# A float32 Fourier-and-feed-forward kernel on one core: buffers in front of TensorE's streamed operands filled up to multiples of 128 bytes

## The chip, the core and the metric

The kernel runs on one core of one Trainium2 chip. The metric is device time in microseconds from the first to the last instruction of one execution, with the little that lies around it; "before" and "after" are medians over several executions.

## The reference

```python
def _attn_ref(x):                       # x: (4, 3008, 256) float32
    X = np.fft.fft(x, axis=1)
    X = np.fft.fft(X, axis=2)
    return X.real.astype(np.float32)

def _moe_ref(x, w_in, w_out):           # x: (12032, 256), w_in: (256, 2048), w_out: (2048, 256)
    h = x @ w_in
    g = h * (1.0 / (1.0 + np.exp(-h)))
    return (g @ w_out).astype(np.float32)
```

The real part of a two-dimensional Fourier transform of each of four batches goes through a two-layer network with a SiLU between the layers.

## The kernel before

**The work.** The Fourier transform over the 3008 positions is split into 47 times 64. The 47-point part writes its result to a scratch tensor in HBM (`a_scr`); the 64-point part reads it back (`a_in`) and leaves, for each batch, three tiles of columns. A tile holds the transformed tokens as columns: tile 0 has 482 columns, tiles 1 and 2 have 512 (`WIDTH`). Symmetry of the transform is used, so each tile has an even half (index 0) and an odd half (index 1), and the first layer's weights are folded beforehand into an even matrix `e` and an odd matrix `o`.

**Split products.** Every large product is made of three passes in the type fp32r, a float32 whose low bits are rounded off, which TensorE streams in one pass. A value is stored as a rounded part (`hi`) and the rest (`lo`), and `split_product` (L451) adds `w_hi*v_hi`, `w_lo*v_hi` and `w_hi*v_lo`. In each matmul the weight (`e_hi`, `e_lo`, `o_hi`, `o_lo`, `wo_hi`, `wo_lo`) is the stationary operand of 128 columns, and the tile's columns (`uv_hi`, `uv_lo`, `g_hi`, `g_lo`) are the operand that TensorE streams, 482 or 512 columns of 4 bytes in each partition.

**A unit.** The 2048 hidden features are 16 blocks of 128. A unit is one block of one tile: 3 x 16 x 4 = 192 units. In each, `layer1` (L456) makes 6 matmuls into the PSUM buffer `ring`, three that stream the even half `uv_hi[j][0]`, `uv_hi[j][0]`, `uv_lo[j][0]`, then three that stream the odd half `uv_hi[j][1]`, `uv_hi[j][1]`, `uv_lo[j][1]` (lines 452, 453, 454 both times). VectorE adds the middle column's term and forms sum and difference (L706 to L711), ScalarE applies SiLU twice (L606 to `g`, L608 to the rounded `g_hi`), GpSimd subtracts (L358, `g_lo`). `layer2` (L468) of the unit three places earlier (`LAG`) then makes 12 matmuls into `acc`, four times the three of lines 483 (`g_hi`), 485 (`g_hi`) and 489 (`g_lo`). So a unit is 18 large matmuls on TensorE. Of the 3456 in all, 128 x 18 = 2304 stream 512 columns and 64 x 18 = 1152 stream 482, of which 192 stream the even half of tile 0, 192 its odd half, and 768 `g_hi` or `g_lo`.

**Other matmuls** are in plain float32: the 47-point part (L429, L430 in the first batch, L414 later), the 64-point part (L447), the folding of the first layer's weights (L503) and small ones for the middle column (L518, L529).

**Order.** It is written out by hand, one stream of instructions for each engine, with a list of jobs (`schedule`, L63) that places the transforms of the next batch between units. Semaphores join the engines. Loads and stores are all issued by SyncE's queue.

**Where the buffers lie.** `sb(...)` (L99) takes SBUF in the order of the declarations (L106 to L149), each buffer behind the one before it, its size rounded up to a multiple of 32 bytes per partition. Buffers of an `early` stack give their place back. The weights come first, all at multiples of 128. From then on the odd sizes are `e_mid` (64 bytes), `um` (6024), and the buffers of tile 0 (482 x 4 = 1928, rounded up to 1952). Start of the buffers that TensorE streams, in bytes of a partition, and what is left over after division by 128:

```
buffer                      start, before   mod 128
uv_hi[0][0]  (even, 482)        144736         96
uv_hi[0][1]  (odd, 482)         146688          0
uv_lo[0][0]  (even, 482)        148640         32
uv_lo[0][1]  (odd, 482)         150592         64
uv_hi, uv_lo of tiles 1 and 2   152544 on      96   (all eight)
g_hi, g_lo (all six)            197600 on      96
xeo                             105920         64
xc0, xc1                        110016 on      64
win                             205792         96
dft64                            18816          0
weights e, o, wo (stationary)    19840 on       0   (all six)
```

The second half of a `g_hi` or `g_lo` buffer begins 2048 bytes on, with the same remainder.

Of the kernel before, what the change touches and what calls it, by code (L numbers as in the profile page):

```python
# [26 lines left out]
P = 128  # L27
BATCH, SEQ, DIM, FF = 4, 3008, 256, 2048
# [5 lines left out]
TILES = K1 // (2 * PAIRS)  # L34
ZERO_PAIR = ZERO_COLS + N2
WIDTH = [ZERO_PAIR + (PAIRS - 1) * P] + [PAIRS * P] * (TILES - 1)
START = [sum(WIDTH[:j]) for j in range(TILES)]
COLS = sum(WIDTH)
FB = FF // P
# [49 lines left out]
def build(nc, x, x_mid, w_in, w_out, dft47_t, mid47_t, dft64_t, fold_t, out):  # L89
    f32, f32r = mybir.dt.float32, mybir.dt.float32r  # L90
# [7 lines left out]
    with ExitStack() as ctx:  # L98
        def sb(name, shape, dt=f32, stack=ctx):  # L99
            return stack.enter_context(nc.sbuf_tensor(name, shape, dt))  # L100
# [7 lines left out]
        e_hi, e_lo = sb("e_hi", [P, FF], f32r), sb("e_lo", [P, FF], f32r)  # L108
        o_hi, o_lo = sb("o_hi", [P, FF], f32r), sb("o_lo", [P, FF], f32r)
        wo_hi, wo_lo = sb("wo_hi", [P, FB, DIM], f32r), sb("wo_lo", [P, FB, DIM], f32r)  # L110
        e_mid = sb("e_mid", [P, FB])

        xin = sb("xin", [ROWS0, XBUF, 4, 2, P])
        xs = sb("xs", [ROWS0, 2, 4, P])
        xeo = sb("xeo", [ROWS0, 2, 2, 2, P])
        with ExitStack() as early:
            fold = sb("fold", [P, 2, 2, P], stack=early)
            um = sb("um", [BATCH, COLS], stack=early)
            xm = sb("xm", [ROWS1, 2, BATCH, HALF], stack=early)
            xm_eo = sb("xm_eo", [ROWS1, 2, BATCH, HALF], stack=early)  # L120
            mid47 = sb("mid47", [ROWS1, 2, 2, K1 // 2], stack=early)
            am = sb("am", [P, BATCH, K1 // 2], stack=early)
# [1 line left out]
        a_out = sb("a_out", [ROWS1, 2, SLOTS // 2, 2, P])  # L124
        a_in = sb("a_in", [P, PAIRS, 2, P])

        u_mid = [sb(f"u_mid{j}", [P, WIDTH[j]]) for j in range(TILES)]
        uv_hi, uv_lo = [], []
        for j in range(TILES):
            with ExitStack() as early:  # L130
                if j == 1:
                    mid_row = sb("mid_row", [1, 4, 512], stack=early)
                if j == 2:
                    wout = sb("wout", [P, FB, DIM], stack=early)
            uv_hi.append([sb(f"uv_hi{j}{s}", [P, WIDTH[j]], f32r) for s in range(2)])
            uv_lo.append([sb(f"uv_lo{j}{s}", [P, WIDTH[j]], f32r) for s in range(2)])
        out_sb = sb("out_sb", [P, 4, 512])
        with ExitStack() as early:
            a_first = sb("a_first", [ROWS1, 2, SLOTS, DIM], stack=early)
# [734 lines left out]
```

## Time and profile before

| | us |
|---|---|
| median of 3 executions | 882.03 (881.65 to 882.26) |
| the profiled execution, its own time | 882.52 |
| its span, from the first to the last instruction | 880.7 |
| TensorE busy with matmuls in the span | 868.3 (99%) |
| GpSimd busy | 558.9 (63%) |
| VectorE, ScalarE busy | 435.5, 435.4 (49% each) |

A matmul's duration in the profile reaches from its start to a modelled end and overlaps its successor, so a row that says 394 ns does not mean that the next one begins 394 ns later; the timeline's starts say when that is.

### The profile page before, as it was taken

The page shows a single profiled execution, that of the slowest core. Times are in us where ns is not written, and L with a number is a line of the kernel's source. Part 1 is how long each engine was busy: PE and PEld are TensorE (multiplying, and loading weights), DVE is VectorE, ACT ScalarE, POOL GpSimd, SP SyncE. Part 2 cuts the span into 40 slices and gives each one's busy share as a digit, 9 for nine tenths or more (in the row PEclk, how much of TensorE's full clock was granted, in tenths as well). Part 3 has the DMA queues.
Part 4 walks back from the last instruction along what each step waited for, and adds up shares of the span by engine and source line. Part 5 has one row for each costly group of instructions (what it writes and reads, how often), then busy time and mean ns, then how long its engine had stood idle before and what let it go on. Part 6 is the DMA issues. An engine that isn't in the chain of part 4 may idle for free.

```text
span 880.7 us, 11289 instructions
## 1 busy us (share of the span) xinstructions
PE 868.3 (99%) x3912; PEld 705.4 (80%) x3912; DVE 435.5 (49%) x660; ACT 435.4 (49%) x474; POOL 558.9 (63%) x321
## 2 busy tenths in 40 slices
PE   6999999999999999999999999999999999999998
PEld 6578878778888887878888887877888888888886
DVE  5375544444554554445545544544545545445452
ACT  2474454454454455445455455455454455445443
POOL 1169878744657996955555997874556556555553
PEclk9999999999999999999999999999999999999999
DMA  9751130030014112021005212003000101000001
GB/s 270 209 144 45 37 93 1 16 104 25 1 55 124 36 34 77 1 60 60 25 0 138 60 36 89 4 0 120 25 1 33 52 0 46 1 1 23 25 1 48
DMA packets 27411, 46.66 MB, mean 53 GB/s; under 512 B 4901, under 2 KB 15881, under 8 KB 27365
## 3 DMA queue, kind: packets, MB, share of 16 engines
q1 hardware_dynamic: 27365, 46.01, 17.8%
q8 instruction: 34, 0.56, 0.3%
q14 instruction: 12, 0.09, 0.0%
HBM read 27.34 MB, written 18.66 MB: 52 GB/s over the span
## 4 chain that ended last, share of the span: by engine, by line
PE 96%; DVE 1%; issue 1%; DMA 0%; ACT 0%; DVEq 0%; ACTq 0%
PE acc L483 20%; PE acc L489 20%; PE acc L485 20%; PE ring L452 10%; PE ring L453 10%; PE ring L454 10%; PE ring L414 2%; PE ring L447 2%; PE acc L503 1%; PE ring L429 1%; PE ring L430 1%; DMA xin<-x_dev 0%; PE ring L529 0%; DVE wo_lo L691 0%; DVE base L706 0%
## 5 line engine op out<-in xcount | busy, mean ns | idle before, releaser
L358 POOL TENSOR_TENSOR g_lo<-g,g_hi 128x1024 fp32r<-128x1024 f32 (+1 forms) x192 | 454.4, 2367 | 285.4 <-ACT g_hi L608 285.4
L606 ACT ACTIVATE g<-h 128x1024 f32<-128x1024 f32 (+1 forms) x192 | 200.4, 1044 | 397.1 <-DVE h L711 396.9
L706 DVE SCALAR_TENSOR_TENSOR base<-u_mid,e_mid,ring 128x512 f32<-128x512 f32 (+1 forms) x192 | 141.3, 736 | 334.7 <-PE ring L454 331.8
L483 PE MATMUL acc<-g_hi,wo_hi 128*128 128x512 f32 (+1 forms) x768 | 301.6, 393 | 0.0
L485 PE MATMUL acc<-g_hi,wo_lo 128*128 128x512 f32 (+1 forms) x768 | 299.3, 390 | 0.0
L489 PE MATMUL acc<-g_lo,wo_hi 128*128 128x512 f32 (+1 forms) x768 | 299.2, 390 | 0.0
L608 ACT ACTIVATE g_hi<-h 128x1024 fp32r<-128x1024 f32 (+1 forms) x192 | 197.1, 1027 | 0.0
L489 PEld LDWEIGHTS acc<-g_lo,wo_hi 128*128 128x128 f32 x768 | 144.7, 188 | 32.4
L485 PEld LDWEIGHTS acc<-g_hi,wo_lo 128*128 128x128 f32 x768 | 144.7, 188 | 30.3
L483 PEld LDWEIGHTS acc<-g_hi,wo_hi 128*128 128x128 f32 x768 | 144.5, 188 | 30.5
L710 DVE TENSOR_TENSOR h<-base,ring 128x512 f32<-128x512 f32 (+1 forms) x192 | 130.1, 678 | 19.4
L711 DVE TENSOR_TENSOR h<-base,ring 128x512 f32<-128x512 f32 (+1 forms) x192 | 128.7, 670 | 0.0
L452 PE MATMUL ring<-uv_hi,e_hi 128*128 128x512 f32 (+1 forms) x192 | 83.1, 433 | 1.0 <-DVE h L711 0.8
L452 PE MATMUL ring<-uv_hi,o_hi 128*128 128x512 f32 (+1 forms) x192 | 75.2, 392 | 0.0
L454 PE MATMUL ring<-uv_lo,e_hi 128*128 128x512 f32 (+1 forms) x192 | 75.0, 390 | 0.0
L453 PE MATMUL ring<-uv_hi,e_lo 128*128 128x512 f32 (+1 forms) x192 | 74.8, 390 | 0.0
L453 PE MATMUL ring<-uv_hi,o_lo 128*128 128x512 f32 (+1 forms) x192 | 74.7, 389 | 0.0
L454 PE MATMUL ring<-uv_lo,o_hi 128*128 128x512 f32 (+1 forms) x192 | 74.5, 388 | 0.0
L452 PEld LDWEIGHTS ring<-uv_hi,e_hi 128*128 128x128 f32 x192 | 36.3, 189 | 11.7 <-issue 3.9
L691 DVE TENSOR_TENSOR uv_lo<-ring,uv_hi 128x512 fp32r<-128x512 f32 (+1 forms) x24 | 16.3, 681 | 57.1 <-ACT uv_hi L597 57.1
L453 PEld LDWEIGHTS ring<-uv_hi,e_lo 128*128 128x128 f32 x192 | 36.4, 190 | 9.4 <-issue 3.4
L454 PEld LDWEIGHTS ring<-uv_lo,o_hi 128*128 128x128 f32 x192 | 36.2, 188 | 8.0
(50 smaller groups left out, 472.0 us busy)
## 6 DMA issues: line engine op xcount, KB each, us to landing
xin<-x_dev SPq DMA_DIRECT2D x28, 384.0 KB, 4.9
out_t<-out_sb SPq DMA_DIRECT2D x32, 256.0 KB, 2.3
a_in<-a_scr SPq DMA_DIRECT2D x48, 128.0 KB, 2.4
a_scr<-a_out SPq DMA_DIRECT2D x12, 384.0 KB, 3.0
out_t<-out_sb SPq DMA_DIRECT2D x16, 241.0 KB, 3.4
win<-w_in SPq DMA_DIRECT2D x4, 512.0 KB, 6.2
wout<-w_out SPq DMA_DIRECT2D x2, 1024.0 KB, 7.5
u_mid<-mid_rows SPq DMA_DIRECT2D x8, 256.0 KB, 3.9
```

Source lines behind the costliest of these rows:

```text
L358: nc.gpsimd.tensor_tensor(g_lo[r % LAG][:, :, 0:WIDTH[j]], g[:, r % 2, :, 0:WIDTH[j]], g_hi[r % LAG][:, :, 0:WIDTH[j]].bitcast(f32), ALU.s ...
L452: nc.tensor.matmul(dst, w_hi, v_hi, start=start, stop=False)
L453: nc.tensor.matmul(dst, w_lo, v_hi, start=False, stop=False)
L454: return nc.tensor.matmul(dst, w_hi, v_lo, start=False, stop=stop)
L483: nc.tensor.matmul(acc[:, a, 0:WIDTH[j]], wo_hi[:, f, w], g_hi[r % LAG][:, s, 0:WIDTH[j]], start=f == 0, stop=False)
L485: nc.tensor.matmul(acc[:, a, 0:WIDTH[j]], wo_lo[:, f, w], g_hi[r % LAG][:, s, 0:WIDTH[j]], start=False, stop=False)
L489: last = nc.tensor.matmul(acc[:, a, 0:WIDTH[j]], wo_hi[:, f, w], g_lo[r % LAG][:, s, 0:WIDTH[j]], start=False, stop=f == FB - 1)
L606: nc.scalar.activation(g[:, r % 2, :, 0:WIDTH[j]], h[:, r % 2, :, 0:WIDTH[j]], ACT.Silu)
L608: nc.scalar.activation(g_hi[r % LAG][:, :, 0:WIDTH[j]], h[:, r % 2, :, 0:WIDTH[j]], ACT.Silu).then_inc(g_hi_ready, 1)
L706: nc.vector.scalar_tensor_tensor(base[:, r % 2, w], u_mid[j][:, :], e_mid[:, f:f + 1], ring[:, half, 0, w], ALU.mult, ALU.add).then_inc(ba ...
L710: nc.vector.tensor_tensor(h[:, r % 2, 0, w], base[:, r % 2, w], ring[:, half, 1, w], ALU.add)
L711: nc.vector.tensor_tensor(h[:, r % 2, 1, w], base[:, r % 2, w], ring[:, half, 1, w], ALU.subtract).then_inc(freed[half], 1)
```

## The change

No instruction is added, removed or moved on any engine. Only sizes of SBUF buffers change: `e_mid` takes 128 bytes instead of 64, `um` 6144 instead of 6024, and `u_mid`, `uv_hi`, `uv_lo` of tile 0 take 2048 bytes instead of 1928, of which the first 482 columns are used as before (for tiles 1 and 2 the slice is the whole buffer).

```diff
-        e_mid = sb("e_mid", [P, FB])
+        e_mid = sb("e_mid", [P, 2 * FB])[:, 0:FB]
...
-            um = sb("um", [BATCH, COLS], stack=early)
+            um = sb("um", [BATCH, COLS + 30], stack=early)
...
-        u_mid = [sb(f"u_mid{j}", [P, WIDTH[j]]) for j in range(TILES)]
+        u_mid = [sb(f"u_mid{j}", [P, 512])[:, 0:WIDTH[j]] for j in range(TILES)]
...
-            uv_hi.append([sb(f"uv_hi{j}{s}", [P, WIDTH[j]], f32r) for s in range(2)])
-            uv_lo.append([sb(f"uv_lo{j}{s}", [P, WIDTH[j]], f32r) for s in range(2)])
+            uv_hi.append([sb(f"uv_hi{j}{s}", [P, 512], f32r)[:, 0:WIDTH[j]] for s in range(2)])
+            uv_lo.append([sb(f"uv_lo{j}{s}", [P, 512], f32r)[:, 0:WIDTH[j]] for s in range(2)])
```

With that every buffer from `xin` on, but for one small one (`am`, 192 bytes, which is a stationary operand), starts at a multiple of 128: `uv_hi[0][0]` at 144896, `g_hi[0]` at 198144, `xeo` at 105984, `win` at 206336. The buffers of the weights stay where they were. The streamed buffers of the last tile lie 544 bytes further on, and the end of the last buffer moves by as much.

## Rows read from the trace of the kernel before

**Rows 1.** The page: TensorE's granted clock in 40 slices; the chain that ended last.

```profile
PEclk9999999999999999999999999999999999999999
...
PE 96%; DVE 1%; issue 1%; DMA 0%; ACT 0%; DVEq 0%; ACTq 0%
```

**Rows 2.** Waits, 100 to 870 us: who for whom, total us, times, longest.

```profile
POOL g_lo L358 <- ACT g_hi L608: 266.4, 171, 3.5
```

**Rows 3.** Timeline of TensorE, 512 wide: start us, duration us, instruction.

```profile
392.49 0.39 PE L452 MATMUL ring<-uv_hi,e_hi 128*128 128x512 f32 x1
...
400.89 0.39 PE L452 MATMUL ring<-uv_hi,e_hi 128*128 128x512 f32 x1
...
401.59 0.39 PE L452 MATMUL ring<-uv_hi,o_hi 128*128 128x512 f32 x1
...
402.29 0.39 PE L483 MATMUL acc<-g_hi,wo_hi 128*128 128x512 f32 x1
...
413.49 0.39 PE L452 MATMUL ring<-uv_hi,e_hi 128*128 128x512 f32 x1
```

**Rows 4.** Timeline of TensorE, 482 wide: seven units without a break.

```profile
277.36 0.39 PE L452 MATMUL ring<-uv_hi,e_hi 128*128 128x482 f32 x1
...
285.93 0.38 PE L452 MATMUL ring<-uv_hi,o_hi 128*128 128x482 f32 x1
...
286.37 0.38 PE L454 MATMUL ring<-uv_lo,o_hi 128*128 128x482 f32 x1
286.58 0.39 PE L483 MATMUL acc<-g_hi,wo_hi 128*128 128x482 f32 x1
...
289.22 0.39 PE L452 MATMUL ring<-uv_hi,e_hi 128*128 128x482 f32 x1
...
305.04 0.39 PE L452 MATMUL ring<-uv_hi,e_hi 128*128 128x482 f32 x1
```

**Rows 5.** TensorE's groups by form, 512 wide: count, busy us, mean ns.

```profile
L489 PE MATMUL acc<-g_lo,wo_hi 128*128 128x512 f32 x512 | 201.5, 394 | 0.0
...
L454 PE MATMUL ring<-uv_lo,o_hi 128*128 128x512 f32 x128 | 50.4, 394 | 0.0
```

**Rows 6.** TensorE's groups by form, 482 wide.

```profile
L483 PE MATMUL acc<-g_hi,wo_hi 128*128 128x482 f32 x256 | 98.0, 383 | 0.0
L485 PE MATMUL acc<-g_hi,wo_lo 128*128 128x482 f32 x256 | 97.8, 382 | 0.0
L489 PE MATMUL acc<-g_lo,wo_hi 128*128 128x482 f32 x256 | 97.8, 382 | 0.0
...
L452 PE MATMUL ring<-uv_hi,o_hi 128*128 128x482 f32 x64 | 24.4, 381 | 0.0
L453 PE MATMUL ring<-uv_hi,o_lo 128*128 128x482 f32 x64 | 24.3, 380 | 0.0
L454 PE MATMUL ring<-uv_lo,o_hi 128*128 128x482 f32 x64 | 24.1, 376 | 0.0
```

**Rows 7.** Timeline: four plain float32 passes of 512 columns, two places.

```profile
41.46 1.88 PE L503 MATMUL acc<-win,fold 128*128 128x512 f32 x4
...
43.40 0.38 PE L453 MATMUL ring<-uv_hi,e_lo 128*128 128x482 f32 x1
...
121.14 1.88 PE L414 MATMUL ring<-xc,dft 120*96 120x512 f32 x4
...
123.08 0.40 PE L453 MATMUL ring<-uv_hi,e_lo 128*128 128x512 f32 x1
```

**Rows 8.** Groups of GpSimd, ScalarE and VectorE that stand in a unit's chain.

```profile
L358 POOL TENSOR_TENSOR g_lo<-g,g_hi 128x1024 fp32r<-128x1024 f32 x128 | 308.0, 2407 | 208.8 <-ACT g_hi L608 208.8
...
L608 ACT ACTIVATE g_hi<-h 128x1024 fp32r<-128x1024 f32 x128 | 133.5, 1043 | 0.0
...
L706 DVE SCALAR_TENSOR_TENSOR base<-u_mid,e_mid,ring 128x512 f32<-128x512 f32 x128 | 95.5, 746 | 240.4 <-PE ring L454 240.4
```

**Rows 9.** Busy us by engine, PE to POOL, where GpSimd is busiest.

```profile
500.00:600.00 100.00, 100.00 (x433) 79.73 (x432) 46.78 (x71) 50.50 (x53) 80.00 (x56) 1.00 0.11 33
```

## The prediction

> **What bounds the kernel now.** I read the page first: 882.5 us for the profiled execution, a span of 880.7. The chain that ended last is TensorE for 96% of the span, and its granted clock is at the upper level, 2.4 GHz, in every slice [rows 1]. The waits come next: from 100 to 870 us the large entries are of other engines waiting for work, as GpSimd, 266.4 us for ScalarE [rows 2]. TensorE waits for nobody there. So TensorE issues matmuls end to end, and only the distance from one matmul's start to the next can change the time.
>
> The third view is therefore the timeline of TensorE, read by starts. At 512 columns five units take 413.49 - 392.49 = 21.00 us, 4.200 each, and 4.200 / 18 = 233.3 ns a matmul. The even three take 401.59 - 400.89 = 0.70 us and the odd three 402.29 - 401.59 = 0.70 us: all alike [rows 3]. At 2.4 GHz 512 columns are 213.3 ns, so 20.0 ns of each matmul are something else. At 482 columns (200.8 ns) seven units take 305.04 - 277.36 = 27.68 us, 3.954 each. The twelve of the second layer take 289.22 - 286.58 = 2.64 us, 220 ns each, 19 above the columns, but the odd three only 286.58 - 285.93 = 0.65 us, 217 each [rows 4]. All the large matmuls together are 2304 x 233.3 + 1152 x 219.7 = 538 + 253 = 791 us of the 882.
>
> **Does the address matter at all?** The change is only about addresses, and the kernel before holds a comparison by itself. In the 512-wide tiles all streamed buffers begin at 96 past a multiple of 128. In the 482-wide tile the rounding scatters them: the even half at 96, 96, 32 in its three matmuls, the odd half at 0, 0, 64, `g` at 96. If the start matters, the odd three must differ from the second layer at 482 columns and not at 512. Durations by form show just that. At 482 wide the odd ones last 381, 380 and 376 ns, mean 379.0, those of `g` 383, 382, 382, mean 382.3 [rows 6]. At 512 wide the last of the three lasts 394 in both groups [rows 5], where at 482 it was 376 against 382. The same lines, the same PSUM buffer, the same place in the unit: 3.3 ns at one width, none at the other. The starts say it too. Taken to the nanosecond over the 39 complete 482-wide units after 60 us, of which [rows 4] shows the pattern, a unit averages 3953.7 ns, and 18 matmuls like those of `g` (660.4 ns per three) would be 3962.4. The 8.7 ns that are missing go to the three odd matmuls, 2.9 each. The even three, none of them at a multiple of 64, gain nothing.
>
> **The change, part by part.** No instruction is added or moved; three padded sizes put all streamed buffers at multiples of 128.
>
> The price per matmul: 2.9 ns from whole units, 3.3 ns from the durations. I take the middle, 3.1. Matmuls that go from 32 or 96 to 0: 2304 with 512 columns, 768 of `g` and 192 even ones with 482, in all 3264. 3264 x 3.1 ns = 10.1 us. That these 3.1 ns hold at 512 columns, where no start but 96 occurs, is carried over from 482. The 192 odd ones of tile 0: two of three are at 0 already, the third goes from 64 to 0; counted at nothing.
>
> Bounds. Below: from the odd group alone, the two matmuls at 0 begin at 285.93 and end with the third's start at 286.37, which is 220 ns each by the row's rounding [rows 4] and 218.0 on average over the 39 units, against 220.1 for `g`: 2.1 ns, 3264 x 2.1 = 6.9 us; less 64 x 5.5 = 0.4 if the third, whose start is followed by 286.58 - 286.37 = 0.21 us (212.5 ns on average), loses what 64 had given it: 6.5 us. Above: that 212.5 for all, 7.6 ns x 3264 = 24.8 us, and 128 x 5.5 = 0.7 for the two others, 25.5 us. In between lies a cost by stretches of 128 bytes: 2048 bytes that begin at 96 touch 17 of them, at 0 they touch 16, while 1928 bytes touch 16 from either. If 20.0 ns are spread over 17 stretches, one is 1.2 ns, which the 482-wide comparison can't show: 2304 x 1.2 = 2.7 us more.
>
> Plain float32 matmuls: `win` begins at 96, `xc` at 64. Four passes from `win` and one matmul of 482 take 43.40 - 41.46 = 1.94 us, so a pass is (1.94 - 0.22) / 4 = 0.430; four from `xc` and one of 512 take 123.08 - 121.14 = 1.94, a pass is (1.94 - 0.233) / 4 = 0.427 [rows 7]. 512 columns at half the rate are 0.427. Where the stream runs at half the pace the start costs nothing that the rows show, so the 80 passes of this kind (48 of L414, 32 of L503) and the 128-wide ones are counted at nothing; at 3.1 ns they would be 0.2 us.
>
> The other engines' buffers move as well. What hides any effect there: a unit's chain behind the first layer is three operations of up to 0.75 us on VectorE, two of about 1.04 on ScalarE and 2.41 on GpSimd [rows 8], some 6.7 us, and the second layer comes three units, 12.6 us, later; GpSimd is busy 80.0 us of 100 at its fullest [rows 9]. With TensorE 1.2% quicker that is 81. Nothing of it becomes late. If the cover were gone, a GpSimd that bound at 80% load would have to be a quarter slower first.
>
> Sum: 882.5 - 10.1 = 872.4 us for the profiled execution; the median lies 0.5 lower, 882.0 - 10.1 = 871.9.
>
> **A rule against the change.** The even and odd rows show 3 ns between a start at 96 and one at 0 [rows 4, 6]. The Trainium skill, Advanced Engine Details and Errata, section SBUF Cachelines, has 16-byte lines in SBUF: accesses that stay on a line run at full speed. All starts of before are multiples of 32, so by this rule alone the change would be worth nothing and the sum would be 882.0. The trace does not agree at 482 columns.
>
> **The rivals.**
>
> (a) Nothing changes: the odd three of tile 0 are quicker for another reason, such as where they stand in the unit. For it: 3 ns is little, and nothing at 512 columns has been seen from another start. Against it: the same place at 512 wide shows no gain [rows 3, 5]. Time 882.0.
>
> (b) The whole overhead goes. A start off the 128-byte grid could break a stream that must supply one column each 0.417 ns, and the 20.0 ns would fall to the 2.5 or so that plain float32 passes show over 426.7 (429.2 ns on average, 0.430 by [rows 7]). Then 2304 x 17.5 + 960 x 16.8 = 40.3 + 16.1 = 56.4 us go, 825.6. For it: only streams at full rate show the excess. Against it: the two matmuls that start at 0 still take 218 ns, 17 above their columns [rows 4]. The Trainium skill, TensorE: Matmul & The Clock Gate, section Back-to-back issue gap, gives N / 2.4 + 2.5 ns, an estimate of 215.8 at 512 columns; by it the end would be about here, and the trace disagrees at 233.3.
>
> (c) Slower. The weights all start at 0 of 128, and TensorE reads the next weight while it streams. If two reads at the same remainder get in each other's way, 0 is the worst start. For it: 64 looks better than 0 in the odd group, 0.21 against 0.22 us, and the last even matmul, before the first start at 0, takes 222.5 ns on average. At 2.4 ns more than 220.1 it costs 3456 x 2.4 = 8.3 us, 890.3. It decides once a matmul from 0 takes over 233.8 ns at 512 columns. Against it: matmuls from 0 are quicker here than those from 96.
>
> **How the numbers follow.** Forecast 0.62, within 856.5 (25.5 us off) and 875.5 (6.5 off), value 871.9, said as 872. Nothing changes 0.14; the whole overhead or most of it 0.13; slower 0.07; the last 0.04 is a gain between none and 6.5 us. A difference of 0.2% (1.8 us) is about what a measurement of this kernel can tell from none. The range takes the forecast's bounds and reaches to no change: 856 to 882.5. Outside lie (b), (c) and half of the little noise above 882. Faster 0.62 + 0.13 + 0.04 = 0.79; same 0.14; slower 0.07.
>
> **What the changed profile would show.** Right: instruction counts as before; a 512-wide unit of 4.14 to 4.15 us in place of 4.200, with the three kinds of matmul still alike; a 482-wide unit of 3.91, now with even, odd and `g` threes all near 0.65; passes of L414 still 0.427; TensorE still without waits. A unit of 4.200 means (a), 3.88 means (b), above 4.21 means (c). It goes wrong if the price at 512 columns is not that at 482, which is 2304 of the 3264 matmuls, or if TensorE begins to wait for an engine whose own buffers moved.

## The result, and the profile after

Over 12 executions each, the changed kernel takes 880.44 us (879.63 to 881.00) against 882.32 (881.59 to 884.01). The ratio is 0.9978, 95% interval 0.9969 to 0.9986: faster by 1.9 us or 0.2%, small but clear of the noise, and a fifth of the 10.1 us that were forecast. It lies inside the stated range of 856 to 882.5, and above the forecast's own bounds, 856.5 to 875.5: in the gain between none and 6.5 us that had been given 0.04. That the range holds it is luck, since its upper end had been drawn out to no change.

Nothing about the kernel's limit changed. The page and the waits from 100 to 870 us, answering to [rows 1, 2]:

```profile
PE 95%; DVE 2%; DMA 2%; issue 1%; ACT 0%; SPq 0%; DVEq 0%; ACTq 0%
...
POOL g_lo L359 <- ACT g_hi L609: 264.6, 171, 3.5
```

TensorE still waits for nobody in the steady part. So the answer is in the distances of its starts, as in [rows 3]. Lines are one higher than before. First at 512 columns, five units:

```profile
391.97 0.39 PE L453 MATMUL ring<-uv_hi,e_hi 128*128 128x512 f32 x1
...
412.89 0.39 PE L453 MATMUL ring<-uv_hi,e_hi 128*128 128x512 f32 x1
```

(412.89 - 391.97) / 5 = 4.184 us a unit where it was 4.200. To the nanosecond, over the 82 units that are complete in the trace, with no other matmul between them and all 18 matmuls of one width, it is 4183.2 ns against 4200.0: 232.4 ns a matmul against 233.3, so 0.9 off and not 3.1. Then tile 0, as in [rows 4]:

```profile
277.00 0.39 PE L453 MATMUL ring<-uv_hi,e_hi 128*128 128x482 f32 x1
...
285.58 0.38 PE L453 MATMUL ring<-uv_hi,o_hi 128*128 128x482 f32 x1
...
286.24 0.39 PE L484 MATMUL acc<-g_hi,wo_hi 128*128 128x482 f32 x1
...
288.88 0.39 PE L453 MATMUL ring<-uv_hi,e_hi 128*128 128x482 f32 x1
...
304.71 0.39 PE L453 MATMUL ring<-uv_hi,e_hi 128*128 128x482 f32 x1
```

The twelve of the second layer still take 288.88 - 286.24 = 2.64 us, and the odd three, whose streams had begun at 0, 0 and 64 and now begin at 0, have risen from 0.65 to 0.66. Seven units take 27.71 us where they took 27.68; over 39 complete units 3960.1 ns against 3953.7. The groups by form say the same. These two answer to the last rows of [rows 5] and [rows 6], where they were 394 and 376:

```profile
L455 PE MATMUL ring<-uv_lo,o_hi 128*128 128x512 f32 x128 | 50.5, 395 | 0.0
...
L455 PE MATMUL ring<-uv_lo,o_hi 128*128 128x482 f32 x64 | 24.3, 380 | 0.0
```

The sum closes: 128 x (4183.2 - 4200.0) ns = -2.15 us and 64 x (3960.1 - 3953.7) ns = +0.41 us, together -1.7; measured -1.9. All of it is the pace of the stream. But with every stream at a multiple of 128 none has the pace that the odd three of tile 0 had shown, and those three have lost it themselves. So a start at a multiple of 128 was not what had made them quick.

### The profile page after: what moved, and what is told of

Its sections match the earlier page's. It is cut to its first block, busy times and chain, and to the rows that moved or that the text cites. A ratio compares the mean times of both kernels' runs of the same rounds, so it can differ in the third digit from the quotient of the medians.

```text
span 879.2 us, 11289 instructions
## 1 busy us (share of the span) xinstructions
PE 866.0 (99%) x3912; PEld 703.5 (80%) x3912; DVE 435.5 (50%) x660; ACT 435.5 (50%) x474; POOL 558.9 (64%) x321
## 4 chain that ended last, share of the span: by engine, by line
PE 95%; DVE 2%; DMA 2%; issue 1%; ACT 0%; SPq 0%; DVEq 0%; ACTq 0%
PE acc L486 20%; PE acc L484 20%; PE acc L490 20%; PE ring L453 10%; PE ring L454 10%; PE ring L455 10%; PE ring L415 2%; PE ring L448 2%; PE acc L504 1%; PE ring L430 1%; PE ring L431 1%; DMA u_mid<-mid_rows 1%; DMA dft<-dft_t 1%; DVE wo_lo L692 0%; DVE base L707 0%
## 5 line engine op out<-in xcount | busy, mean ns | idle before, releaser
L454 PEld LDWEIGHTS ring<-uv_hi,o_lo 128*128 128x128 f32 x192 | 36.1, 188 | 7.8
```

The lines of the kernel that those rows point to most:

```text
L454: nc.tensor.matmul(dst, w_lo, v_hi, start=False, stop=False)
```

## The experiments

**First: which start gives which pace.** My next theory was one of 64-byte stretches (written out below). A kernel of matmuls alone can hold many addresses in one run. Its core, one series of 25:

```diff
+            for i in range(64):  # 512 wide from 32
+                s, w = [8][i % 1], [0, 128, 256, 384][i % 4]
+                nc.tensor.matmul(acc[:, i % 4, 0:512], wt[:, w:w + 128], mv[:, s:s + 512], start=True, stop=True)
```

> A kernel that computes nothing of the reference: after one load and two roundings TensorE runs 25 series of 64 fp32r matmuls, back to back, each series with one width and one set of start addresses of the streamed operand (a 128-aligned buffer read from 0, 16, 32, 64 or 96 bytes on); the weights rotate over four 128-column blocks. Stretch theory (TensorE reads the streamed operand in stretches of 64 bytes, 6.67 ns each at 2.4 GHz; the distance of two starts is columns + 13.3 ns + a pad until the next start's remainder by 64 comes round, a full 64 bytes when the end already has it): 512 wide from any one start 233.3 ns (the changed kernel's 232.4 at 0 would be left to explain); 482 wide from any one start 220.0; 512 wide with starts at 0 and 32 in turn 230.0; at 0 and 64 in turn 233.3; at 0, 16, 32, 48 in turn 228.3; at 48, 32, 16, 0 in turn 231.7; 482 wide at 0 and 32 in turn 216.7; 480 wide 220.0, 496 wide 226.7, 504 wide 226.7. Alignment theory (a start off the multiple of 64 or 128 costs by itself): 512 wide 232.4 from 0 and 233.3 from 32 and 96, 482 wide 218 from 0 and 220 from 32 and 96, starts in turn give the mean of their own values. Weight theory (the weight read's remainder against the streamed one's decides): the series with weights from 32 differ from those with weights from 0.

The timeline folds each series into one row, so a row's start taken from the next row's, by 64, is the distance of two matmuls. The streams of lines 55, 58, 61, 64 and 67 start at 0, 32, 64, 96 and 16:

```profile
27.54 14.71 PE L55 MATMUL acc<-mv,wt 128*128 128x512 f32 x64
42.08 15.10 PE L58 MATMUL acc<-mv,wt 128*128 128x512 f32 x64
57.02 14.82 PE L61 MATMUL acc<-mv,wt 128*128 128x512 f32 x64
71.68 15.09 PE L64 MATMUL acc<-mv,wt 128*128 128x512 f32 x64
86.61 14.99 PE L67 MATMUL acc<-mv,wt 128*128 128x512 f32 x64
...
301.64 14.81 PE L112 MATMUL acc<-mv,wt 128*128 128x512 f32 x64
316.29 15.10 PE L115 MATMUL acc<-mv,wt 128*128 128x512 f32 x64
331.23 15.10 PE L118 MATMUL acc<-mv,wt 128*128 128x512 f32 x64
346.17 15.09 PE L121 MATMUL acc<-mv,wt 128*128 128x512 f32 x64
```

From 0: (42.08 - 27.54) / 64 = 0.227 us. From 32: 0.233. From 64: 0.229. From 96: 0.233. The last rows decide. Line 112 streams from 96 as line 64 does, with the weights 32 bytes further on, and takes (316.29 - 301.64) / 64 = 0.229 in place of 0.233. Line 115 streams from 0 as line 55 does, with the weights from 32, and takes 0.233 in place of 0.227; so does line 118, with the weights from 64. The stream's own start is the same in each pair, so the alignment theory falls. The stretch theory had 0 and 32 in turn right (230.0), but not 0 (226.7, not 233.3), not 0, 16, 32, 48 in turn (231.2, not 228.3), and at other widths not 482 with 0 and 32 in turn (220.0, not 216.7), 480 (216.7, not 220.0) and 496 (223.3, not 226.7). The weight theory stands: what counts is how the stream lies to the weights. At 482 columns all of 0, 32, 64 and 96 read 220.0. One PSUM bank in place of four changed nothing.

With that, the addresses read differently. Taken modulo 256, the weights of this kernel are at 128. The **distance** of a stream from its weights, modulo 256, is in the kernel before 96 for everything in tiles 1 and 2 and for `g`, and in tile 0 it is 224, 224, 32 for the even three and 128, 128, 192 for the odd. The change makes it 128 for all.

**Second: three kernels moved as wholes**, run together with the first and expected before its result was seen.

```diff
 e_all64
-        e_mid = sb("e_mid", [P, 2 * FB])[:, 0:FB]
+        e_mid = sb("e_mid", [P, FB])
 e_all32
-        e_mid = sb("e_mid", [P, 2 * FB])[:, 0:FB]
+        e_mid = sb("e_mid", [P, 2 * FB + 8])[:, 0:FB]
 e_lo32 (and g_lo likewise)
-            uv_lo.append([sb(f"uv_lo{j}{s}", [P, 512], f32r)[:, 0:WIDTH[j]] for s in range(2)])
+            uv_lo.append([sb(f"uv_lo{j}{s}", [P, 544], f32r)[:, 8:8 + WIDTH[j]] for s in range(2)])
```

> The changed kernel without the filling of e_mid: every streamed buffer, of all tiles, begins at 64 past a multiple of 128. If only the remainder by 64 counts, this is the changed kernel: 880.4 us, 512-wide unit 4.183 us, ratio to before 0.998. If multiples of 128 count by themselves, it is slower than the changed kernel, at 882.3 or above (512-wide unit 4.200).

Measured 874.96 us, ratio 0.9916 (0.9902 to 0.9929): neither theory's value, and 5.5 us under the changed kernel. The distance is 64 here. Two rows, the first matmuls of 512-wide units four units apart:

```profile
389.38 0.39 PE L453 MATMUL ring<-uv_hi,e_hi 128*128 128x512 f32 x1
...
405.86 0.39 PE L453 MATMUL ring<-uv_hi,e_hi 128*128 128x512 f32 x1
```

16.48 / 4 = 4.120 us, 18 x 228.9 ns, what the series read for a stream 64 past its weights. Filling up `e_mid`, one of the three parts of the change, cost the kernel those 5.5 us.

> The changed kernel with 32 bytes more in front: every streamed buffer begins at 32 past a multiple of 128, tile 0 included. Stretch theory: the 512-wide unit is 4.200 us as before, and tile 0's unit 3.960 where before it was 3.954, since the two joints from a start at 32 to one at 0 and back are gone: 882.3 + 64 x 0.0064 = 882.7 us. Alignment theory: the even and g matmuls of tile 0 stay at 220.1 and the odd ones rise by 2.9: 882.3 + 192 x 0.0029 = 882.9 us, and a 512-wide unit of 4.200. Both say slower than the changed kernel by 2.3 us or more.

Measured 882.56 us, 1.0001 (0.9992 to 1.0010). The total hits both theories' value and neither is right: the 512-wide unit is 4.217 us, not 4.200, and that of tile 0 is 3.920, not 3.960, and 128 x 0.017 = 2.2 us lost meet 64 x 0.034 = 2.2 us gained.

```profile
277.77 0.38 PE L453 MATMUL ring<-uv_hi,e_hi 128*128 128x482 f32 x1
...
301.30 0.38 PE L453 MATMUL ring<-uv_hi,e_hi 128*128 128x482 f32 x1
...
392.78 0.39 PE L453 MATMUL ring<-uv_hi,e_hi 128*128 128x512 f32 x1
...
405.42 0.40 PE L453 MATMUL ring<-uv_hi,e_hi 128*128 128x512 f32 x1
```

23.53 / 6 = 3.922 and 12.64 / 3 = 4.213. A total alone would have confirmed a false theory.

> The changed kernel, with the lo buffers (uv_lo, g_lo) read from 32 bytes past a multiple of 128 and the hi buffers from 0. Each three of matmuls then streams 0, 0, 32. Stretch theory: two of three joints cost half a stretch less, 6.67 ns per three, a 512-wide unit is 4.16 us or less and one of tile 0 3.92: about 7 us off, 874 to 875 us. Alignment theory: a third of the matmuls lies worse than in the changed kernel, a 512-wide unit of 4.19 us and a time of 881 to 882.

Measured 873.17 us, 0.9897 (0.9882 to 0.9912), a 512-wide unit of 4.134 us (82 complete units), one of tile 0 of 3.932. That is 1 us below the stretch theory's 874 to 875 and 8 below the alignment theory's 881, while the series run with it had refuted the basis of both. The edit does not test either cleanly. Each lengthened buffer is 128 bytes longer than before and moves what lies behind it, so this kernel holds four distances: 128 for `uv_hi` and two of the three `g_hi`, 0 for the other `g_hi`, 160 for the even `uv_lo` and two of the three `g_lo`, 32 for the odd `uv_lo` and the other `g_lo`. I take nothing from it but that this mix is quicker than 128 alone (4.183) or 160 alone (4.217).

**Third: the distance swept.** 61 series of 36, as in the first kernel, with the stream 0 to 480 bytes past the weights.

> Again a kernel that computes nothing of the reference: 61 series of 36 fp32r matmuls on TensorE, weights at multiples of 128, the streamed operand 0, 32, 64 ... 480 bytes past the weights' place by 256 (distance), 512 and 482 wide, and 16, 48 ... 240 past; three with weights and stream moved together; some with weights of 96, 64 and 32 columns. Distance theory (the read of the next weight and the streamed read get in each other's way, by the distance of their addresses modulo 256 or more): the series with both moved together read the same as at the same distance (226.7 and 228.9 ns); 512 wide 226.7 at 0, 233.3 at 32, 228.9 at 64, 233.3 at 96, 232.4 at 128, 234.3 at 160, 233.3 at 192 and 224, and the same again at 256 on if the period is 256; with weights of 32 columns the difference between 0 and 96 shrinks to a quarter. Alignment theory (the streamed start by itself): weights moved along make a difference, the number of weight columns none, 0 and 128 and 256 are alike.

Lines 55 to 79 are 512 wide at distances 0, 32, 64, 96, 128, 160, 192, 224 and 256:

```profile
21.22 8.36 PE L55 MATMUL acc<-mv,wt 128*128 128x512 f32 x36
29.42 8.57 PE L58 MATMUL acc<-mv,wt 128*128 128x512 f32 x36
37.82 8.41 PE L61 MATMUL acc<-mv,wt 128*128 128x512 f32 x36
46.07 8.57 PE L64 MATMUL acc<-mv,wt 128*128 128x512 f32 x36
...
79.71 8.56 PE L76 MATMUL acc<-mv,wt 128*128 128x512 f32 x36
88.11 8.35 PE L79 MATMUL acc<-mv,wt 128*128 128x512 f32 x36
96.29 8.57 PE L82 MATMUL acc<-mv,wt 128*128 128x512 f32 x36
```

In ns, from the starts (leaving out the first six of each series):

```
distance      0      32     64     96     128    160    192    224    256    288    320    352
512 wide    227.1  233.3  228.8  233.4  233.5  234.4  233.3  233.3  226.7  233.3  228.8  233.5
482 wide    219.9  220.0  220.0  220.0  219.9  216.7  217.9  219.9  220.0  220.0  220.0  220.0
```

The values repeat after 256 (and at 1024: 226.7; at 1120, which is 96 again: 233.4). Stream and weights moved together by 32 or 64 bytes still read 226.8 at distance 0. At the odd multiples of 16 up to 240 the 512-wide value lies between 231.0 and 236.2, the latter at 240; even 8 bytes past is 233.3. So of the distances tried 0 is a narrow best at 512. At 482 columns the odd multiples of 16 lie between 213.3, at 176 and 240, and 221.0, at 208. Lines 190 and 196 are 176 and 240:

```profile
387.66 7.85 PE L190 MATMUL acc<-mv,wt 128*128 128x482 f32 x36
395.35 8.12 PE L193 MATMUL acc<-mv,wt 128*128 128x482 f32 x36
403.31 7.87 PE L196 MATMUL acc<-mv,wt 128*128 128x482 f32 x36
411.01 8.37 PE L199 MATMUL acc<-mv,wt 128*128 128x512 f32 x36
```

That is 7.69 / 36 = 0.214 us and 7.70 / 36 = 0.214 us, 213.3 ns without the first six.

The expectation for narrower weights was met in its number and not in its reason. Weights of 32 columns, distance 0 and 96:

```profile
493.86 8.51 PE L229 MATMUL acc<-mv,wt 128*32 128x512 f32 x36
502.20 8.55 PE L232 MATMUL acc<-mv,wt 128*32 128x512 f32 x36
510.60 0.40 PE L233 MATMUL acc<-mv,wt 128*128 128x512 f32 x1
```

8.34 / 36 = 0.232 and 8.40 / 36 = 0.233: the difference shrinks from 6.3 to 1.6 ns, the expected quarter, but because distance 0 gets worse (231.8), not because 96 gets better (233.4). With 64 and 96 columns it is as small already, 1.2 and 1.1 ns, so it doesn't go by the number of columns. Fewer weight columns did not quicken the stream at distance 0, so "two reads collide, less reading is less loss" is too simple.

**Fourth: the distance in the kernel itself.**

```diff
 e_rel0: all streams 128 bytes on
-        e_mid = sb("e_mid", [P, 2 * FB])[:, 0:FB]
+        e_mid = sb("e_mid", [P, 2 * FB + 32])[:, 0:FB]
 e_w128: the weights 128 bytes on, streams where the change put them
+        e_mid = sb("e_mid", [P, 2 * FB])[:, 0:FB]
         e_hi, e_lo = sb("e_hi", [P, FF], f32r), sb("e_lo", [P, FF], f32r)
...
-        e_mid = sb("e_mid", [P, 2 * FB])[:, 0:FB]
 e_both32: as e_w128, weights and streams another 32 bytes on
```

> The changed kernel with 128 bytes more in front of all streamed buffers: they are still at multiples of 128, but now at 128 past a multiple of 256, as the weights are. Distance theory: a 512-wide unit 18 x 226.7 = 4.081 us, one of tile 0 3.960: 882.4 - 128 x 0.119 + 64 x 0.006 = 867.6 us. Alignment theory: the same as the changed kernel, 880.4.

> The changed kernel with every streamed buffer where the change put it and the weights moved: e_mid stands ahead of e_hi, so that e, o and wo lie 128 bytes further on, at multiples of 256. Distance theory: as the kernel before it, 867.6 us. Alignment theory: no buffer that TensorE streams has moved, so 880.4 us.

> As the kernel with the weights moved, and 32 bytes more in front of weights and streamed buffers alike: all of them are at 32 past a multiple of 256, none at a multiple of 64. Distance theory: still 867.6 us. Alignment theory: 882.5, as with all streamed buffers at 32.

Measured 868.57, 867.36 and 868.82 us; ratios 0.9843 (0.9830 to 0.9857), 0.9829 (0.9815 to 0.9842) and 0.9846 (0.9832 to 0.9859). All three lie within 1.3 us of the distance theory's 867.6 and 11 us or more below the alignment theory's. The 512-wide unit is 4.080 us in each, tile 0's 3.960; with the same units the three totals still differ by 1.5 us, where the interval of each is some 2.4 us wide. Four units of the one with the weights moved:

```profile
387.15 0.39 PE L453 MATMUL ring<-uv_hi,e_hi 128*128 128x512 f32 x1
...
403.47 0.39 PE L453 MATMUL ring<-uv_hi,e_hi 128*128 128x512 f32 x1
```

16.32 / 4 = 4.080. This kernel settles that the streams' starts alone don't set the pace: every buffer that TensorE streams lies where the change put it, only the weights (and the small `e_mid`) moved, and 13.1 us go. Nor is it the weights' start alone: with the weights left in place and the streams moved the gain is the same, within the noise. And with everything at 32 past, no buffer at a multiple of 64, it stays. Against the kernel before, 128 x (4.080 - 4.200) + 64 x (3.960 - 3.954) = -15.0 us; with the weights moved -14.9 were measured.

The pace in the kernels, a unit's length by 18, beside that of the lone series, in ns a matmul:

```
distance    512: series, kernel     482: series, kernel
0           226.7 to 227.1, 226.7   219.9, 220.0
64          228.8, 228.9            220.0, 220.0 or 222.2
96          233.4, 233.3
128         233.5, 232.4            219.9, 220.0
160         234.4, 234.3            216.7, 217.8
```

Two places differ. At 128 the changed kernel is 1.1 ns quicker than the series, and that is the change's gain at 512 columns, since the series read 96 and 128 alike. No run shows why. At 64 the kernel without the filling of `e_mid` has tile 0 units of 3.960 us in the first batch and of 4.000 in the three others, with the same addresses: 3.990 on average where the series' 220.0 makes 3.960. That closes its sum as well: 128 x (4.120 - 4.200) + 64 x (3.990 - 3.954) = -7.9 us, measured -7.5. Five units in the first batch and five in the second:

```profile
78.95 0.38 PE L453 MATMUL ring<-uv_hi,e_hi 128*128 128x482 f32 x1
...
98.75 0.38 PE L453 MATMUL ring<-uv_hi,e_hi 128*128 128x482 f32 x1
...
286.84 0.39 PE L453 MATMUL ring<-uv_hi,e_hi 128*128 128x482 f32 x1
...
306.84 0.39 PE L453 MATMUL ring<-uv_hi,e_hi 128*128 128x482 f32 x1
```

**Fifth: which joint counts, and which types.** A joint is the passage from one matmul to the next, in which the stream of the one meets the weights of the other. Series with two remainders in turn, so that a stream is at distance 0 from its own weights and not from the next ones, or the reverse; other widths; bfloat16 and float32.

> A third kernel that computes nothing of the reference: series of 36 matmuls on TensorE. In some, streams and weights alternate between two remainders by 256, so that a matmul's stream is at distance 0 from its own weights and 32 or 96 from those of the next, or the other way round. If the stream gets in the way of the next weights' read, 512 wide reads 226.7 ns where the next distance is 0 and 233.3 where it is 32 or 96; if of its own weights' read, the reverse; if the joints between all reads in their order count, something else than these two. 448, 384, 320 and 256 wide from 0 and 96: by a fixed cost per collision 96 stays 6.7 ns above 0 at 448 too; 384 was 173.3 from both. bfloat16, 512 wide, from 0, 32, 64, 96, 128 and 176 bytes past, and plain float32 from 0, 32 and 96: if a stream at half the bytes per ns has slack, none of them depends on the distance, 215.8 ns or so for bfloat16 and 429 per pass for float32; a theory of starts or distances for all types has them differ by some ns.

```profile
25.71 8.50 PE L59 MATMUL acc<-mv,wt 128*128 128x512 f32 x36
34.05 8.46 PE L62 MATMUL acc<-mv,wt 128*128 128x512 f32 x36
42.35 7.97 PE L65 MATMUL acc<-mv,wt 128*128 128x482 f32 x36
...
121.18 8.08 PE L101 MATMUL acc<-mv,wt 128*128 128x482 f32 x36
129.11 8.08 PE L104 MATMUL acc<-mv,wt 128*128 128x482 f32 x36
...
168.12 7.93 PE L119 MATMUL acc<-mb,wb 128*128 128x512 bf16 x35
175.89 7.93 PE L122 MATMUL acc<-mb,wb 128*128 128x512 bf16 x35
183.66 13.90 PE L125 MATMUL acc<-raw 128*128 128x512 f32 x32
197.40 13.90 PE L128 MATMUL acc<-raw 128*128 128x512 f32 x32
```

Line 59, 0 from its own and 32 from the next: 8.34 / 36 = 0.2317; line 62, the reverse: 8.30 / 36 = 0.2306. With 96 in place of 32 the two are 234.1 and 230.2 ns. Neither is 226.7, so neither of the two joints alone sets the pace, and one series is slower than with 96 at both (233.4). At 482 columns lines 65 and 68, 0 and 32 in the two orders, read 216.6 and 217.7, where 0 and 32 each by itself read 219.9 and 220.0: a mix is not the mean of its parts. bfloat16 (line 119: 7.77 / 36 = 0.2158, one record of the 36 is missing) reads 215.8 ns at all six distances, float32 (13.74 / 32 = 0.429) 429.2 ns a pass at all three. Of the three types only fp32r depends on the distance. Float32 has 4 bytes a column too, but takes 429.2 ns for 512 of them, and bfloat16 has 2. At 256 and 320 columns 0 and 96 read alike, at 384 it is 173.3 and 176.8, at 448 202.7 and 205.2, which is 2.5 ns apart where a fixed cost per collision had 6.7.

One more thing stands in these rows. Lines 101 and 104, 482 wide at distances 176 and 240, read 219.9 and 220.0 (7.93 / 36 = 0.220). In the sweep the same two read 213.3. The same addresses can settle at either of two paces, as tile 0 did at distance 64. What ran before is what differs on TensorE; that it decides is not shown, as no run changed it by itself.

**Sixth: the better version**, expected before the fifth's result was seen. The sweep had 213.3 ns at 482 columns for distances 176 and 240, 226.7 at 512 for 0. Two kernels, from the one with the weights moved, read tile 0's buffers from 240 or 176 bytes on (60 or 44 columns), with a view of the `g` buffers by tile:

```diff
+        def tile_view(buf, j):
+            at = 60 if j == 0 else 0
+            return buf[:, at:at + WIDTH[j]]
...
-            uv_hi.append([sb(f"uv_hi{j}{s}", [P, 512], f32r)[:, 0:WIDTH[j]] for s in range(2)])
+            uv_hi.append([tile_view(sb(f"uv_hi{j}{s}", [P, 576], f32r), j) for s in range(2)])
```

> The kernel with the weights moved to multiples of 256, all 512-wide streams at distance 0, and the 482-wide streams of tile 0 (uv and g buffers) read from 240 bytes past. Distance theory with the values of the second series kernel: 226.7 ns at 512 columns and 213.3 at 482, a unit of 4.080 and of 3.840 us, so 64 x 0.120 = 7.7 us under the kernel with the weights moved, 859.7 us. If the values of a lone series don't hold in the mix, the tile 0 unit stays above 3.90 and the time above 863.

> As the kernel before it, with the 482-wide streams 176 bytes past. The series read 213.3 ns there as well: 859.7 us, a unit of tile 0 of 3.840. The two distances should agree within the noise.

Measured 863.14 us with 240, ratio 0.9783 (0.9770 to 0.9796), and 868.50 with 176, 0.9841 (0.9827 to 0.9854). Seven units of tile 0 with 240:

```profile
272.11 0.38 PE L461 MATMUL ring<-uv_hi,e_hi 128*128 128x482 f32 x1
...
298.99 0.38 PE L461 MATMUL ring<-uv_hi,e_hi 128*128 128x482 f32 x1
```

26.88 / 7 = 3.840, 18 x 213.3, the quicker pace. The time missed its expectation all the same, 863.14 for 859.7. Of the 43 complete units of tile 0 only 36 run at 3.840, and 7, those next to a transform's matmuls or to units of mixed width, at 3.94 to 3.96. And the three units at the start of a tile, whose second layer still streams the tile before, gain nothing: in tile 0 they take 4.06 us, and 4.05 with the weights moved alone. The 36 account for what was won over that kernel: 36 x 0.120 = 4.3 us, and 867.36 - 863.14 = 4.2. With 176 the units settle at 3.960 and nothing is won. So that the two distances should agree was wrong as well: they differ by 5.4 us. The version with 240 beats both kernels, by 2.2% and 2.0%.

## Why the prediction was wrong

**What bounds the kernel** was right: TensorE waits for nobody before and after, and unit counts times unit lengths give the measured difference within 0.2 us.

**"Does the address matter at all?"** is the step that failed. It found a true difference, 8.7 ns per tile 0 unit, and the rows were read as a comparison of the stream's start alone: 0, 0, 64 against 96. That the weights lie at 128 modulo 256 for all of them looked like a constant, and so was left out; but what varied was as well the distance to them, 128, 128, 192 against 96, and the mix of distances within a unit. A comparison that has several variables moving together can't tell them apart, and the control at 512 columns only excluded the place in the unit. The kernel with the weights moved shows that the start by itself does not set the pace: the streams' starts unchanged, 867.4 us in place of 880.4. Why the odd three were quick stays open. Lone series at their distances read 219.9, 219.9 and 217.9, together 657.7 ns, and the three took 648.6; no series has their mix.

The working had a slip too. The 8.7 ns do not all belong to the odd three: in the same 39 units these are 11.8 ns below three of `g` (648.6 for 660.4), and the even three, which "gain nothing", take 2.9 more (663.3).

**The price, 3.1 ns**, carried from 482 to 512 columns, was the mis-sized term. At 512 the change's distance, 128, is worth 233.3 - 232.4 = 0.9 ns in the kernel, and in a lone series nothing (233.5). At 482 it is worth 0.1 ns for `g` (220.0 for 220.1), and the odd three lost 9.4 ns together, from 648.6 to 658.0, where I had counted nothing for them. The prediction did name the 512 columns as the place where it could fail.

**The bound from below**, 6.5 us of gain, was too high for the same reason; it was a bound on the reading of the row, not on the theory behind it. Both bounds also took the distance of two single starts, 218.0 and 212.5 ns, as the price of one address. Single joints differ where the addresses don't: before the change, in the 512-wide tiles with every stream at 96, the three of each group read 236.4, 232.1 and 231.6 ns, and after it, at 482 columns, 218 and 222 in turn. Only whole repeats of the pattern can be compared.

The **rule against the change** and **rival (a)**, that nothing changes, were nearest in time, 1.6 us off with their 882.0. But starts at multiples of 32 are not all alike, 226.7 to 234.4 ns in the sweep, and (a)'s reason, another cause for the odd three, came with the wrong example. **Rival (b)** was right that a part of the overhead can go by addresses, 6.7 of the 20 ns, but the best that any fp32r run shows is 226.7 ns at 512 columns. The Trainium skill, TensorE: Matmul & The Clock Gate, section Back-to-back issue gap, has N / 2.4 + 2.5 ns for the gap of an isolated matmul, an estimate of 215.8 at 512; the third series kernel agrees for bfloat16, 215.8 ns, and disagrees for fp32r. **Rival (c)** had the right pair of addresses, the stream's and the weight's, and the wrong sign: equal remainders by 256 are the best case at 512 columns, not the worst. That the two reads get in each other's way is not shown. The Trainium skill, the same page, section Step-by-step: what each phase is for, has two independent SBUF read ports and no cost to the running matmul from the next weights' load. For bfloat16 no series here shows a dependence; for fp32r the pace does depend on where the weights lie: moving them alone by 128 bytes took 5.7 ns from each 512-wide matmul.

**The float32 passes and the other engines**, counted at nothing, were right: passes read 429 ns at all three distances, and no wait appeared.

What stays open is the mechanism. The pace depends on the distance modulo 256, on both joints, on the stream's and the weights' column counts, and on something that no run here isolates (213.3 or 220.0 ns at the same addresses). I have no model that gives these values, and the "two reads collide" picture does not fit the narrower weights.

## What to carry to other kernels

When TensorE is the bound and streams fp32r, measure starts per matmul against the columns at the granted clock; of the 20 ns above 512 columns that this kernel had, 6.7 hung on how streamed buffers lie to the weights, and 13.3 stayed at the best distance. Putting both at the same remainder by 256 took one more line here, moving `e_mid` ahead of the weights, and was worth 1.5% on top of the change, 1.7% with it. Aligning the streamed buffers alone gave 0.2%, and bfloat16 and float32 showed no dependence at 512 columns. Before a difference inside a trace is used as an experiment, list everything that differs between the two sides, addresses of the other operand included; then try the address pairs in a kernel of matmuls alone, and check the winner in the real one, since a lone series need not settle at the pace of the mix: 213.3 ns at two distances became 213.3 at one and 220.0 at the other.

## What the runs showed of the hardware that was not expected

At the full granted clock, steady series of fp32r matmuls of 512 columns and 128 weight columns start 226.7 to 236.2 ns apart, by the distance of stream and weights modulo 256; moving both together by 32 or 64 bytes changes nothing. In the changed kernel one distance, 128, has 232.4 where the series had 233.5. Steady series repeat patterns of a few values (231, 232, 237 ns at 96; 229, 237, 238 at 128; 226 and 227 at 0), so one gap between two starts says nothing about an address. At 482 columns the same addresses have two steady paces at three distances: 213.3 and 220.0 ns at 176 and 240, 220.0 and 222.2 at 64.
